# Dense operands placed 0, 16, 32 or 48 bytes past multiples of 64 in SBUF

## The diff under test

A helper `shifted` allocates 16 elements (64 bytes) more than a tensor needs and hands out the part that begins `off` elements of 4 bytes in. With it `u`, `wr` and `xk` begin 16 bytes past a multiple of 64, `t`, `b` and `a` 32 bytes, `h` and `bt` 48 bytes. `w`, `s`, `as`, `xr` and `m2a` stay at 0. Since the slices that the matmuls read begin at multiples of 64 bytes within their tensors, they all take over the offset of their tensor. `gap` grows and `edge` shrinks by 256 bytes. No instruction, shape or wait is changed.

```diff
--- before.py
+++ after.py
@@ -103,16 +103,21 @@
         def sem(name):
             return ctx.enter_context(nc.semaphore(name))
 
+        def shifted(name, shape, off, dt=f32, stack=ctx):
+            n = math.prod(shape[1:])
+            x = sb(name, [128, n + 16], dt, stack)[:, off:off + n]
+            return x if len(shape) == 2 else x.rearrange("p (a b) -> p a b", a=shape[1])
+
         yT = sb("yT", [128, B, DC, ST])
         mu = sb("mu", [128, 2, 2, DC])
         even = sb("even", [128, 8])
         with ExitStack() as layers:
-            u_hi, u_lo = sb("u_hi", [128, DC, 2 * CH], f32r, layers), sb("u_lo", [128, DC, 2 * CH], f32r, layers)
-            h_hi, h_lo = sb("h_hi", [128, 8, CH], f32r, layers), sb("h_lo", [128, 8, CH], f32r, layers)
+            u_hi, u_lo = shifted("u_hi", [128, DC, 2 * CH], 4, f32r, layers), shifted("u_lo", [128, DC, 2 * CH], 4, f32r, layers)
+            h_hi, h_lo = shifted("h_hi", [128, 8, CH], 12, f32r, layers), shifted("h_lo", [128, 8, CH], 12, f32r, layers)
         xr_hi, xr_lo = sb("xr_hi", [128, 4 * MOVE], f32r), sb("xr_lo", [128, 4 * MOVE], f32r)
-        b_hi, b_lo = sb("b_hi", [128, 1024], f32r), sb("b_lo", [128, 1024], f32r)
+        b_hi, b_lo = shifted("b_hi", [128, 1024], 8, f32r), shifted("b_lo", [128, 1024], 8, f32r)
         as_hi = sb("as_hi", [128, 4, 512], f32r)
-        a_hi, a_lo = sb("a_hi", [128, 4, 384], f32r), sb("a_lo", [128, 4, 384], f32r)
+        a_hi, a_lo = shifted("a_hi", [128, 4, 384], 8, f32r), shifted("a_lo", [128, 4, 384], 8, f32r)
         with ExitStack() as summing:
             as_lo = sb("as_lo", [128, 4, 512], f32r, summing)
         as_sum = sb("as_sum", [128, 4, 512])
@@ -151,20 +156,20 @@
             mask = sb("mask", [128, 3, COLS], stack=attn)
             ident = sb("ident", [128, 128], stack=attn)
         with ExitStack() as sums:
-            t_hi, s_hi = sb("t_hi", [128, 4, 2 * CH], f32r, sums), sb("s_hi", [128, 4, 512], f32r, sums)
+            t_hi, s_hi = shifted("t_hi", [128, 4, 2 * CH], 8, f32r, sums), sb("s_hi", [128, 4, 512], f32r, sums)
             with ExitStack() as lows:
-                t_lo, s_lo = sb("t_lo", [128, 4, 2 * CH], f32r, lows), sb("s_lo", [128, 4, 512], f32r, lows)
-            t_sum, s_sum = sb("t_sum", [128, 4, 2 * CH], f32, sums), sb("s_sum", [128, 4, 512], f32, sums)
+                t_lo, s_lo = shifted("t_lo", [128, 4, 2 * CH], 8, f32r, lows), sb("s_lo", [128, 4, 512], f32r, lows)
+            t_sum, s_sum = shifted("t_sum", [128, 4, 2 * CH], 8, f32, sums), sb("s_sum", [128, 4, 512], f32, sums)
             c_sum = sb("c_sum", [128, 6, CH], f32, sums)
-        wr_hi, wr_lo = sb("wr_hi", [128, 2, 1024], f32r), sb("wr_lo", [128, 2, 1024], f32r)
-        bt_hi = sb("bt_hi", [128, 4, 1024], f32r)
+        wr_hi, wr_lo = shifted("wr_hi", [128, 2, 1024], 4, f32r), shifted("wr_lo", [128, 2, 1024], 4, f32r)
+        bt_hi = shifted("bt_hi", [128, 4, 1024], 12, f32r)
         with ExitStack() as summing:
-            bt_lo = sb("bt_lo", [128, 4, 1024], f32r, summing)
-        bt_sum = sb("bt_sum", [128, 4, 1024])
-        gap = sb("gap", [128, 256])
-        xk_hi, xk_lo = sb("xk_hi", [128, 4 * MOVE], f32r), sb("xk_lo", [128, 4 * MOVE], f32r)
+            bt_lo = shifted("bt_lo", [128, 4, 1024], 12, f32r, summing)
+        bt_sum = shifted("bt_sum", [128, 4, 1024], 12)
+        gap = sb("gap", [128, 320])
+        xk_hi, xk_lo = shifted("xk_hi", [128, 4 * MOVE], 4, f32r), shifted("xk_lo", [128, 4 * MOVE], 4, f32r)
         xa = [sb("xa0", [128, 2 * MOVE])]
-        edge = sb("edge", [128, 256])
+        edge = sb("edge", [128, 192])
         m2a_hi, m2a_lo = sb("m2a_hi", [128, 4, 1024], f32r), sb("m2a_lo", [128, 4, 1024], f32r)
         xa.append(sb("xa1", [128, 2 * MOVE]))
         ps = ctx.enter_context(nc.psum_tensor("ps", [128, 8 * 512], f32))
```

## The program it belongs to

```python
# 1: attention over a local window of 16 and 24 block summaries (max of k, mean of v)
k_sum, v_sum = k.reshape(B, H, 24, 32, D).max(3), v.reshape(B, H, 24, 32, D).mean(3)
x = softmax([mask(q @ k.T / 8), q @ k_sum.T / 8 + log(32)]) @ [v, v_sum]
# 2: low-rank mixing over the sequence, then a two-layer MLP, 512 -> 2048 -> 512
u = x + (x.T @ U @ V).T
x = u + maximum(u @ w_ch1, 0) @ w_ch2
# 3: channel mixing with the previous token, a 512 -> 1024 -> 512 MLP and a gate
xk = mu_k * x + (1 - mu_k) * x_prev;  xr = mu_r * x + (1 - mu_r) * x_prev
out = sigmoid(xr @ w_r) * (maximum(xk @ w_k, 0) ** 2 @ w_v)
```

## Where the time went without the edit

| what | before |
|---|---|
| median of three runs | 507.56 us (507.14 to 508.5) |
| time of the profiled execution | 507.54 us |
| its span in the trace | 505.7 us |
| mean granted TensorE clock | 0.996 |
| TensorE matmuls, busy | 495.8 us (98%), 3808 matmuls |
| weight loads, busy | 472.5 us (93%), 3808 loads |
| VectorE, ScalarE, GpSimd busy | 315.6, 236.4, 93.1 us |
| dense matmuls among the groups read | 1500 of 384 columns, 1080 of 256, 144 of 512: 2724 |
| all idle time of TensorE before matmuls that waits explain | about 8 us, the largest 2.7 |

### Its profile

How to read it: one execution, slowest core, us unless ns; L and a number is a source line. 1 busy time by engine, 2 the same in 40 slices (tenths; PEclk the granted TensorE clock), 3 DMA queues, 4 the chain that set the end, 5 groups by cost and what they waited for, 6 DMA issues and landing times.

```text
span 505.7 us, 9632 instructions
## 1 busy us (share of the span) xinstructions
PE 495.8 (98%) x3808; PEld 472.5 (93%) x3808; DVE 315.6 (62%) x691; ACT 236.4 (47%) x469; POOL 93.1 (18%) x117
## 2 busy tenths in 40 slices
PE   8999999999999999999999999998899999999997
PEld 7779999999999999999999999997899999999997
DVE  5776654654455255577777586787857575757552
ACT  6585531442343254363534525525837373636451
POOL 6694310301000001400000000003222130405040
PEclk9999999999999999999999999999899999999999
DMA  8998533112012021243213121320010101010101
GB/s 275 345 269 244 162 120 102 43 43 84 15 71 83 1 85 43 72 136 103 106 42 109 61 83 56 111 84 0 2 43 2 41 1 43 1 41 1 43 1 42
DMA packets 13133, 40.61 MB, mean 80 GB/s; under 512 B 1728, under 2 KB 2240, under 8 KB 13088
## 3 DMA queue, kind: packets, MB, share of 16 engines
q1 hardware_dynamic: 12656, 39.20, 24.4%
q10 hardware_dynamic: 432, 0.79, 0.4%
HBM read 36.84 MB, written 3.15 MB: 79 GB/s over the span
## 4 chain that ended last, share of the span: by engine, by line
PE 89%; DVE 4%; ACT 3%; DMA 2%; issue 2%; SPq 0%; DVEq 0%
PE ps L1201 66%; PE ps L1527 11%; PE ps L1445 9%; PE ps L1256 2%; DVE bt_sum L1091 1%; DMA wraw<-in_w 1%; DMA vT<-in_vT 1%; PE ps L1204 1%; ACT P L584 1%; DVE bt_lo L1118 1%; DVE scratch L1135 0%; ACT as_hi L702 0%; DVE P L846 0%; ACT bt_hi L697 0%; ACT a_hi L771 0%
## 5 line engine op out<-in xcount | busy, mean ns | idle before, releaser
L1201 PE MATMUL ps<-h_hi,w_hi 128*128 128x384 f32 x256 | 87.1, 340 | 0.2 <-DVE yT L1050 0.2
L1201 PE MATMUL ps<-h_hi,w_lo 128*128 128x384 f32 x256 | 85.8, 335 | 0.0
L1201 PE MATMUL ps<-h_lo,w_hi 128*128 128x384 f32 x256 | 85.7, 335 | 0.0
L560 POOL TENSOR_TENSOR as_sum<-scratch 128x256 f32<-128x256 f32 x24 | 18.9, 787 | 242.9 <-DVE scratch L1135 242.9
L1201 PE MATMUL ps<-u_hi,w_hi 128*128 128x384 f32 x160 | 55.2, 345 | 0.0
L1201 PE MATMUL ps<-xk_hi,m2a_lo 128*128 128x256 f32 x192 | 54.4, 284 | 0.0
L1201 PE MATMUL ps<-xk_lo,m2a_hi 128*128 128x256 f32 x192 | 54.4, 283 | 0.0
L1201 PE MATMUL ps<-xk_hi,m2a_hi 128*128 128x256 f32 x192 | 54.4, 283 | 0.0
L1201 PE MATMUL ps<-u_hi,w_lo 128*128 128x384 f32 x160 | 53.7, 335 | 0.0
L1201 PE MATMUL ps<-u_lo,w_hi 128*128 128x384 f32 x160 | 53.6, 335 | 0.0
L1201 PEld LDWEIGHTS ps<-h_hi,w_hi 128*128 128x128 f32 x256 | 48.1, 188 | 2.0 <-issue 1.5
(11 more groups left out here) (178 smaller groups left out, 1185.4 us busy)
## 6 DMA issues: line engine op xcount, KB each, us to landing
wraw<-in_w SPq DMA_DIRECT2D x42, 512.0 KB, 3.5
vwin<-in_vw SPq DMA_DIRECT2D x7, 580.5 KB, 11.9
kT<-in_kT SPq DMA_DIRECT2D x8, 400.0 KB, 8.8
vT<-in_vT SPq DMA_DIRECT2D x8, 384.0 KB, 9.2
out<-scratch SPq DMA_DIRECT2D x11, 256.0 KB, 2.0
qt<-in_qT SPq DMA_DIRECT2D x6, 384.0 KB, 10.6
vwin<-in_vw SPq DMA_DIRECT2D x1, 387.0 KB, 9.3
qt<-in_qT ACTq DMA_DIRECT2D x1, 384.0 KB, 7.2
```

Of the source, the lines that this page charges most:

```text
L560: nc.gpsimd.tensor_tensor(summed_a(n), x, y, op).then_inc(a_step, 1)
L1201: return nc.tensor.matmul(o, lhsT, rhs, start=start, stop=stop)
```

## Forecast, written ahead of the run

The prediction took TensorE to bound the kernel through the step between dense matmuls. Its likeliest case was 507.6 us minus 0, with a small lean to gain: 507.2 us, range 495 to 509.5 us.

## Timing with the edit

About level: a run takes 0.5% more time than it did.

The kernel after the change takes 509.84 us (median of 4 runs, 509.64 to 510.95), beside 507.35 us for the kernel before on the same chip. The ratio is 1.005 with a 95% interval of 1.0028 to 1.0072: about 2.5 us slower.

A forecast was written before the change was run, and what follows sets the result against it.

The forecast's parts named there:

- TensorE bounds the kernel, and only the matmul step counts: Whole kernel: TensorE busy 98% of the span, 89% of the chain; other engines' costs lie mostly in its shadow.
- The excess of 13 ns, 32 cycles, over the stream in every step of the kernel before: Every dense matmul: about 13 ns beyond streaming its columns, whatever its length or pair of tensors.
- the seven steps that were read: 512-column matmuls before the change: seven steps in 1.58 us, 225.7 ns each, where the stream takes 213.3.
- A fixed price of handing over, and the addresses do not matter: Steps between dense matmuls: the 32 cycles are the price of switching to the next weights, so the change gives 0.
- 507.6 minus 0, with a small lean to gain: Sum of the likeliest case for the whole kernel: no change from 507.6 us, leaned slightly to 507.2 us.
- The rival, that aligned reads collide and offsets give up to 36 us back: Dense matmuls: weight and moving reads collide; at most 2,724 x 13.3 ns = 36 us back, a quarter 9 us.
- The way to the slower side, a stream past a line touching one line more, 2 to 5 us: Streams 16 or 48 bytes past a line: two to four cycles in each of 2,724 matmuls, up to 512 us.

## Afterwards

### Why the prediction was wrong

**The main cause.** The kernel is 2.5 us slower because the change takes apart the common residue that all operands of the dense matmuls had by 256 bytes (the remainder of the start address divided by 256). Without it the step from one dense matmul to the next is irregular and on the mean longer for 384 columns (175.5 ns in place of 173.5, 2.70 us over some 1440 steps) and 512 columns (231.7 in place of 227.8, and 232.4 with the 13 longest of 143; 0.66 us), and a little shorter for 256 (119.2 in place of 119.9, 0.81 us back). That nets 2.56 us, matched step by step; the span grew by 2.2, and the rest of the kernel varies by about 1 us between executions. Three other layouts that kept a common residue by 256 bytes, one of them with every dense operand 32 bytes further on, one with bases moved by multiples of 512 and one with streams 256 bytes off their weights, had the steps of before and times within 0.1% of it. Three that broke it had unequal steps and were 0.2 to 0.3% slower (for the least of them, the 64 bytes of room alone, the interval is 0 to 0.32%).

**TensorE bounds the kernel, and only the matmul step counts: right.** The other engines' busy times did not move by more than 0.1 us, and the steps account for the loss to within what varies between executions.

**The excess of 13 ns, 32 cycles, over the stream in every step of the kernel before: read rightly for 256 and 384 columns.** With common residues it is 13.3 ns at 256 and 13.5 at 384 columns on the mean. At 512 the seven steps that were read, 225.7 ns each, are not typical: the 143 steps take 227.8 on the mean, from 225 to 236, an excess of 14.5 ns. The Trainium skill, "TensorE: Matmul & The Clock Gate", section "Wait — 56ns, not 53.3ns?", gives about 2.5 ns over N / 2.4 GHz for the back-to-back matmuls measured there; the page's example of such a row is in bf16. No bf16 matmul runs here, and the trace does not agree for fp32r: the matmuls of the kernel before have 13 ns or more on the mean, and the measured number decides.

**"A fixed price of handing over, and the addresses do not matter", the likeliest case: the step that failed.** The equal excess of all pairs was taken as a sign of a fixed price. That it was equal came from equal residues: in the kernel before all dense operands have one residue by 256 bytes, so the trace could not tell the two. Once they differ, single 256-column steps take 112 to 125 ns and 384-column steps 170 to 181. So the term that the sum put at nothing, "507.6 minus 0, with a small lean to gain", came to 2.56 us more. What holds of the reading is that most of the excess stays: in no layout tried did its mean at 256 columns fall under 28 of 32 cycles (118.4 ns), so a fixed price may well be a part of it.

**The rival, that aligned reads collide and offsets give up to 36 us back: wrong too.** Offsets do change the excess, from 32 cycles to 30 at 256 columns, but from 32 to 37 at 384 and from 35 to 44 at 512 (means before and after the change, times 2.4 GHz). With unequal residues the excess grows with the length of the stream, in all four layouts that have them. This kernel has more long streams, 1470 and 143 against 1078 short ones. None of the disturbed layouts came near an excess of zero.

**The way to the slower side, a stream past a line touching one line more, 2 to 5 us: right in size, wrong in mechanism.** Its price of two to four cycles for each matmul came from no row, so the size was met by luck. With all dense operands 32 bytes past a multiple of 64 the time was 507.79 us beside 507.6 and no step changed. With all at multiples of 64, but tensors moved by 64 bytes each, the steps' sum grew by 1.06 us.

**The bytes that were looked at.** Only the offsets were weighed. The 64 bytes of room per tensor, which the diff shows as plainly, do as much harm as the offsets: alone they add 1.06 us to the sum of the steps, the offsets alone 0.91, of 2.13. The range ended at 509.5 us, and the time was 509.84.

**What stays open.** Why unequal residues cost more with longer streams was not shown. The weight load of the next matmul runs beside the stream, and a collision of those two reads fits, but no run separated it from the moving reads of neighbouring matmuls. Accesses of VectorE, ScalarE and GpSimd were not varied either; that the unequal steps repeat to the nanosecond speaks against them (in the kernel with the 64 bytes of room alone, the starts of the matmuls of w_lo with a lie apart by 117, 118, 113, 120, 112, 120 ns, the same six again, and each of the next eight times within 1 ns of them). Whether the period is 128 or 256 bytes is open as well. So is whether a layout gains that keeps the common residue for 384 and 512 columns and gives it up for 256, where unequal residues shortened the step by 0.5 to 1.5 ns: no kernel did that.

### What to carry to other kernels

Where matmuls follow each other without waits, read the step between starts and its spread, not only busy time: a single value for every pair may come from something that all pairs have in common, such as their addresses. Before you add even 64 bytes to a tensor, look at what it moves behind it; here a layout in which all matmul operands keep one residue by 256 bytes gave the steadiest steps, and for streams of 384 and 512 columns the shortest on the mean. To test a layout idea, pad by 512 bytes so that the residues stay, and change one of them at a time.

### What the runs showed of the hardware that was not expected

- The step of back-to-back fp32r matmuls with 128 by 128 weights depends on SBUF addresses. With operands equal by 256 bytes it is N / 2.4 GHz plus 13.3 to 14.5 ns on the mean (119.9, 173.5, 227.8 ns); at 256 columns over nine in ten steps are 120 ns, at 384 nearly all 173 to 175, while at 512 they spread from 225 to 236. With unequal ones the means were 118.4 to 119.4, 174.9 to 175.5 and 231.4 to 231.7 ns over four layouts.
- What counts is the difference of addresses, not the address: 32 bytes added to all changed no step.
- A layout with differences of 64, 128 and 192 bytes disturbs as much as one with 16, 32 and 48 (1.06 and 0.91 us in the sum); a difference of 256 does not (no step changed).
- Executions differ by more than these layouts do: two kernels with the steps of before had profiled spans of 504.6 and 504.4 us beside its 505.7, and 31 runs of the kernel before lay between 506.42 and 509.32 us. An effect of 0.2% was seen surely only in the steps.
